# Running the low-weight product of the input projections as pairs of 64-row matmuls

## The chip, the cores and the metric

The kernel runs on one NeuronCore of one Trainium2 chip. The metric is the device time of one execution in microseconds (us); the time of a kernel is the median of several runs.

## The reference

A causal mixing of each token with its six predecessors is followed by two feed-forward layers. D is 192, the hidden width is 2048, and there are 2 x 4096 = 8192 tokens.

```python
w = exp(weight_gen - max); w = w / (sum(w) + 1e-9)      # 7 taps, 8 heads
attn = sum over k of w[..., k] * x shifted by 6 - k      # (8192, 192)
h = attn @ w_in;  x2 = (h * sigmoid(h)) @ w_out          # first layer
h = x2 @ w_in2                                           # second layer
P = a0 + a1*h + a2*h^2 + a3*h^3
Q = 1 + |b0|*|h| + |b1|*h^2
out = (P / (Q + 1e-6)) @ w_out2
```

## The kernel before

The tokens are cut into 16 blocks of 512 (NT). The hidden width is cut into 8 steps (STEPS) of two 128-column tiles. For each block b and step i, TensorE computes the input projection of layer 1 (`in1`), its output projection (`out1`), and the same for layer 2 of an earlier block (`in2`, `out2`). The hidden tile of a step lies in PSUM as `h1` or `h2`, two banks of 512 columns, one for each of the two tiles (index q).

The input projections keep float32 precision with float32r operands: x and the weights are each split into a high and a low part. The 192 input rows are 128 rows ("a") and a tail of 64 rows ("b"). For the tail, `xb_hl` holds x's high part in partitions 0 to 63 and its low part in partitions 64 to 127, and `win_b_hi` and `win_b_lo` hold the 64 rows of the weights' high and low part twice, once in each half. `in_proj` (line 322) runs five products, each for q = 0 and 1, with 128 rows and 512 columns: a high x high, weights low x high, weights high x low, and the tail's x high and low with the weights' high part and then with their low part.

The splits are made once for each block and layer. ScalarE writes the high parts (`split_hi`, line 471: one copy of 128 x 512 and two of 64 x 256), VectorE subtracts to get the low parts (`split_lo`, line 615). The x of layer 1 is split at step 7 of the block before, the x of layer 2 at step 0 of the block after.

The order of the work is written out by hand for each engine (the functions named `body` and `alone`); semaphores join the engines, and each engine works through its own list in order. In a step of the steady part TensorE runs `out1`, `out2`, then `in1` of the next step and `in2`. At step 7 of a block `transpose_x1` of the next block comes ahead of these. `in2` writes `h2`, so it waits until VectorE has read the earlier step's `h2` to the end (`numerator_end`, line 639, semaphore `s_num`). That reader follows ScalarE's `square` (484), `slope` (492) and `scaled_abs` (503), and VectorE's `numerator_start` (631). `square` frees nothing by itself; it starts when `in2` is through. At step 7 ScalarE's list has `split_hi` of the next block first and `square` behind it. In the last block there is no `in1` left and `alone` runs.

Of the kernel before, what the change touches and what calls it, by code (L numbers as in the profile page):

```python
# [5 lines left out]
def causal_mix_then_two_ffn_kernel(  # L6
# [18 lines left out]
    fp32 = mybir.dt.float32  # L25
    fp32r = mybir.dt.float32r
    ALU = mybir.AluOpType
    ACT = mybir.ActivationFunctionType
    X = mybir.AxisListType.X

    P = 128
# [8 lines left out]
    NT = J * P  # L40
    HALO = K - 1
    ROWS = J + HALO
    DB = D - P
# [12 lines left out]
    with ctx:  # L56
        def sb(name, shape, dt=fp32):
            return ctx.enter_context(nc.sbuf_tensor(name, shape, dt))
# [4 lines left out]
        def sem(name):  # L63
            return ctx.enter_context(nc.semaphore(name))


        win_a_hi = [sb(f"win{n}_a_hi", [P, F], fp32r) for n in (1, 2)]
        win_a_lo = [sb(f"win{n}_a_lo", [P, F], fp32r) for n in (1, 2)]
        win_b_hi = [sb(f"win{n}_b_hi", [P, F], fp32r) for n in (1, 2)]
        win_b_lo = [sb(f"win{n}_b_lo", [P, F], fp32r) for n in (1, 2)]  # L70
        wout = [sb(f"wout{n}", [P, FT, D]) for n in (1, 2)]

        xa_hi = [sb(f"x{n}_a_hi", [P, NT], fp32r) for n in (1, 2)]
        xa_lo = [sb(f"x{n}_a_lo", [P, NT], fp32r) for n in (1, 2)]
        xb_hl = [sb(f"x{n}_b_hl", [P, NT], fp32r) for n in (1, 2)]
        tap_stat = sb("tap_stat", [P, TPP, H])


# [44 lines left out]
        s_t1 = sem("s_t1")  # L123
        s_x1_hi = sem("s_x1_hi")
        s_x1_lo = sem("s_x1_lo")
        s_in1 = sem("s_in1")
        s_silu = sem("s_silu")
        s_out1 = sem("s_out1")
# [1 line left out]
        s_t2 = sem("s_t2")  # L130
        s_x2_hi = sem("s_x2_hi")
        s_x2_lo = sem("s_x2_lo")
        s_in2 = sem("s_in2")
        s_sq = sem("s_sq")
        s_lin = sem("s_lin")
# [39 lines left out]
        def only1(b):  # L175

            return isinstance(b, int) and b == 0
# [15 lines left out]
        def hidden1(b, i):  # L193
            return h2 if only1(b) and i % 2 else h1

        def hidden2(b, i):
            return y2 if borrows_y2(b, i) else h1 if only2(b) and i % 2 == 0 else h2
# [9 lines left out]
        def tail_in(psum, q):  # L207

            return psum[q * DB:(q + 1) * DB, 1, 0:NT // 2].rearrange("p (c n) -> p c n", n=P)

        def tail(b_hl, part, q):

            return b_hl[part * DB:(part + 1) * DB, :].rearrange("p (c q n) -> p c q n", q=2, n=P)[:, :, q, :]

        def x1_psum(b):

            return y2 if only1(b) else h1
# [93 lines left out]
        def _(pe):  # L311
# [7 lines left out]
                    last = nc.tensor.transpose(dst[:, 1, c * P:(c + 1) * P], src[:, c, P:P + 2 * DB], ident[:, :])  # L319
                last.then_inc(done, 1)  # L320

            def in_proj(n, h, i, done, split=None):


                pairs = [(win_a_hi[n], xa_hi[n]), (win_a_lo[n], xa_hi[n]), (win_a_hi[n], xa_lo[n]),
                         (win_b_hi[n], xb_hl[n]), (win_b_lo[n], xb_hl[n])]
                for c, (w, v) in enumerate(pairs):
                    if split and c in (0, 2, 3):
                        hi, lo, b = split
                        if c == 0:  # L330
                            pe.wait_ge(hi, b * 3 + 1)
                        elif c == 2:
                            pe.wait_ge(lo, b * 3 + 1)
                        else:
                            pe.wait_ge(hi, b * 3 + 3)
                            pe.wait_ge(lo, b * 3 + 3)
                    for q in range(2):
                        f = 2 * i + q
                        last = nc.tensor.matmul(h[:, q, :], w[:, f * P:(f + 1) * P], v[:, :],  # L339
                                                start=(c == 0), stop=(c == len(pairs) - 1))  # L340
                last.then_inc(done, 1)

            def out_proj(n, y, g, i, done, halves=None):
# [18 lines left out]
            def in1(b, i):  # L362
                if only1(b):
                    pe.wait_ge(s_win_lo, win_lo_count(i))
                if i == 0 and not only1(b):
                    pe.wait_ge(s_x1_hi, b * 3 + 3)
                    pe.wait_ge(s_x1_lo, b * 3 + 3)
                elif only1(b):
                    when(pe, s_silu, i - 1)
                else:  # L370
                    pe.wait_ge(s_silu, b * STEPS + i)
                in_proj(0, hidden1(b, i), i, s_in1, (s_x1_hi, s_x1_lo, b) if i == 0 and only1(b) else None)

            def out1(b, i):
                pe.wait_ge(s_silu, b * STEPS + i + 1)
# [9 lines left out]
            def in2(b, i):  # L385
                if only1(b) and i == 0:
                    pe.wait_ge(s_silu, STEPS)
                    pe.wait_ge(s_win_hi, 4)
                    pe.wait_ge(s_win_lo, 2 * len(WIN_CUTS[0]) + 2 * len(WIN_CUTS[1]))
                if only2(b) and i == 0:  # L390
                    pe.wait_ge(s_silu, NB * STEPS)
                elif late(b) and i == LAG:
                    pe.wait_ge(s_y2s, b)
                elif only2(b) or borrows_y2(b, i) or borrows_y2(b, i - 1):
                    when(pe, s_num, b * STEPS + i - 1)
                else:
                    when(pe, s_num, b * STEPS + i)
                in_proj(1, hidden2(b, i), i, s_in2, (s_x2_hi, s_x2_lo, b) if i == 0 else None)

            def out2(b, i):  # L400
                pe.wait_ge(s_g2, b * STEPS + i + 1)
# [66 lines left out]

        @block.scalar
        def _(act):  # L470
            def split_hi(psum, a_hi, b_hl, b, transposed, done):

                act.wait_ge(transposed, b + 1)
                nc.scalar.activation(a_hi[:, :], psum[:, 0, :], ACT.Copy).then_inc(done, 1)
                for q in range(2):
                    nc.scalar.activation(tail(b_hl, 0, q), tail_in(psum, q), ACT.Copy).then_inc(done, 1)

            def silu(b, i):
                m = b * STEPS + i
# [67 lines left out]
            def body(b):  # L547
                first = isinstance(b, int) and b == 0
                for i in range(STEPS):
                    if i == STEPS - 1 and have(b + 1):  # L550
                        split_hi(h1, xa_hi[0], xb_hl[0], b + 1, s_t1, s_x1_hi)
                    if i == STEPS - 1 and have(b - 2):
                        act.wait_ge(s_stored, 16 * (b - 1))
                    if i > 0 and have(b - 1):
                        square(b - 1, i - 1)
                        slope(b - 1, i - 1)
                        scaled_abs(b - 1, i - 1)
                    if i == 0 and have(b - 2):
                        square(b - 2, STEPS - 1)
                        slope(b - 2, STEPS - 1)  # L560
                        scaled_abs(b - 2, STEPS - 1)
                    if i == 0:
                        silu(b, 0)
                    if i == 0 and have(b - 1):
                        split_hi(y1, xa_hi[1], xb_hl[1], b - 1, s_t2, s_x2_hi)
                    if i % 2 == 1 and not (late(b - 1) and i == STEPS - 1):
                        estimate(pair(b - 1, i - 1))
                    if i == LAG - 1 and have(b - 2):
                        drain_y2(b - 2)
                    if first and i == STEPS - 1:  # L570
                        act.wait_ge(s_coefs, 2)
                    if first and i == 2:
                        taps_exp(2)
                    if first and i == 4:
                        split_win_hi(1)
                    if i < STEPS - 1 and have(b):
                        silu(b, i + 1)

            def alone(b):


                estimate([(b - 1, STEPS - 3)])

                act.wait_ge(s_out1, (b + 1) * STEPS)
                y = y1[:, :, 0:2 * D].rearrange("p c (q d) -> p c q d", d=D)
                nc.scalar.activation(heads(y1s[:, :, :]), y[:, :, :, 0:P], ACT.Copy).then_inc(s_y1s, 1)
                nc.scalar.activation(tails(y1s[:, :, :]), y[:, :, :, P:D], ACT.Copy).then_inc(s_y1s, 1)
                root(b - 1, STEPS - 2)
                split_hi(y1, xa_hi[1], xb_hl[1], b, s_t2, s_x2_hi)
                root_squared(b - 1, STEPS - 2)  # L590
                before = (b - 1, STEPS - 1)
                square(*before)
                scaled_abs(*before)
                slope(*before)
                for i in range(STEPS):
                    square(b, i)
                    scaled_abs(b, i)
                    slope(b, i)
                    if i == 0:
                        estimate([before])  # L600
                    estimate([(b, i)])
                drain_y2(b - 1)
                drain_y2(b)
# [1 line left out]
            taps_exp(0)  # L605
            act.wait_ge(s_const, 1)
            split_win_hi(0)
            split_hi(x1_psum(0), xa_hi[0], xb_hl[0], 0, s_t1, s_x1_hi)
            taps_exp(1)
            iterations(act, body)  # L610
            alone(NB - 1)
# [255 lines left out]
```

## Time and profile before

| what | value |
|---|---|
| time, median of 3 runs (lowest to highest) | 1326.1 us (1324.23 to 1329.01) |
| span of the profiled execution (the page gives no other time for it) | 1327.3 us |
| TensorE (PE) busy | 1284.5 us, 97% |
| TensorE's weight loads (PEld) busy | 1170.4 us, 88% |
| VectorE (DVE) busy | 1193.9 us, 90% |
| ScalarE (ACT) busy | 1009.5 us, 76% |

The span is that of one execution under the profiler, and all row times are from it. Busy shares are of the span. Matmuls overlap each other and their recorded ends are modelled, so the cost of one in a row of many is the distance between starts.

### The profile page before, as it was taken

To read this page: it belongs to the slowest core of one execution; us is meant where nothing else is said; L and a number is where in the kernel's file an instruction comes from. 1 tells how busy PE (TensorE), PEld (TensorE's weight loads), DVE (VectorE), ACT (ScalarE), POOL (GpSimd) and SP (SyncE) were. 2 spreads that over 40 slices of the span, in tenths; PEclk is the share of its full clock that TensorE was granted. 3 is DMA by queue.
4 is the path that set the end of the run, shared out by engine and by line. 5 is a ranking of instruction groups with operands and counts; after the bars stand their busy time and mean duration, and the time that the engine had idled before them with its cause. 6 is when DMAs were issued, how large, how long until landed. Compare 5 with 4: busy or idle time off the path is not lost.

```text
span 1327.3 us, 18041 instructions
## 1 busy us (share of the span) xinstructions
PE 1284.5 (97%) x6848; PEld 1170.4 (88%) x6848; DVE 1193.9 (90%) x1149; ACT 1009.5 (76%) x1012; POOL 1.7 (0%) x8
## 2 busy tenths in 40 slices
PE   2999999999999999999999999999999999999888
PEld 2888999999999999999999999999999999999777
DVE  6979898989989899898999989899898999987997
ACT  3467877877877877877877877877877877878975
POOL 0000000000000000000000000000000000000000
PEclk9999999999999999999999999999999999999989
DMA  9400000000000000000000000000000000000000
GB/s 255 106 6 4 28 12 30 12 30 0 12 30 12 30 0 12 30 12 30 12 30 0 12 30 12 30 0 13 28 12 30 12 30 0 12 0 13 1 0 24
DMA packets 10373, 31.46 MB, mean 24 GB/s; under 512 B 1013, under 2 KB 5491, under 8 KB 9713
## 3 DMA queue, kind: packets, MB, share of 16 engines
q1 hardware_dynamic: 10352, 31.19, 7.6%
q8 instruction: 13, 0.21, 0.1%
q14 instruction: 8, 0.06, 0.0%
HBM read 24.89 MB, written 6.29 MB: 23 GB/s over the span
## 4 chain that ended last, share of the span: by engine, by line
PE 92%; ACT 3%; DVE 2%; issue 1%; DMA 1%; SPq 0%; DVEq 0%; ACTq 0%
PE y L350 48%; PE h L339 42%; DMA num<-in_moe_w_in_dram 1%; DVE den L654 1%; PE y L317 1%; PE h L317 0%; ACT inv L515 0%; ACT L482 0%; DVE num L637 0%; ACT num L500 0%; PE y L339 0%; ACT g L482 0%; DVE den L661 0%; DVE num L645 0%; PE y L319 0%
## 5 line engine op out<-in xcount | busy, mean ns | idle before, releaser
L350 PE MATMUL y<-wout,g 128*128 128x192 f32 x2048 | 353.6, 326 | 1.5 <-ACT g L482 1.5
L350 PEld LDWEIGHTS y<-wout,g 128*128 128x128 f32 x2048 | 338.0, 190 | 10.7 <-ACT g L482 1.9
L350 PE MATMUL y<-wout,num 128*128 128x192 f32 x1920 | 331.7, 326 | 1.7 <-DVE num L673 1.5
L350 PEld LDWEIGHTS y<-wout,num 128*128 128x128 f32 x1920 | 315.2, 190 | 2.4 <-DVE num L673 1.8
L482 ACT ACTIVATE g<-h 128x1024 f32<-128x1024 f32 x128 | 131.4, 1027 | 168.1 <-PE h L339 161.7
L637 DVE TENSOR_TENSOR num<-num,sq 128x1024 f32<-128x1024 f32 x128 | 156.4, 1222 | 68.2 <-ACT num L500 68.2
L339 PE MATMUL h<-x_a_hi,win_a_hi 128*128 128x512 f32 x504 | 176.8, 432 | 11.1 <-DVE num L645 6.0
L490 ACT ACTIVATE sq<-h 128x1024 f32<-128x1024 f32 x124 | 126.7, 1022 | 66.5 <-PE h L339 66.0
L661 DVE SCALAR_TENSOR_TENSOR den<-den,inv 128x1024 f32<-128x1024 f32 x127 | 150.0, 1218 | 27.7 <-ACT inv L520 27.7
L654 DVE SCALAR_TENSOR_TENSOR den<-sq,babs,den 128x1024 f32<-128x1024 f32 x128 | 163.6, 1278 | 1.7 <-ACT den L507 1.2
L645 DVE SCALAR_TENSOR_TENSOR num<-h,aneg,num 128x1024 f32<-128x1024 f32 x124 | 158.9, 1282 | 3.0
L339 PE MATMUL h<-x_a_hi,win_a_lo 128*128 128x512 f32 x504 | 157.4, 394 | 0.0
L339 PE MATMUL h<-x_b_hl,win_b_hi 128*128 128x512 f32 x504 | 156.9, 393 | 0.3 <-DVE x_b_hl L621 0.3
L339 PE MATMUL h<-x_a_lo,win_a_hi 128*128 128x512 f32 x504 | 156.8, 392 | 0.0
L339 PE MATMUL h<-x_b_hl,win_b_lo 128*128 128x512 f32 x504 | 156.8, 392 | 0.0
L500 ACT ACTIVATE num<-h,aneg 128x1024 f32<-128x1024 f32 x124 | 149.1, 1203 | 1.6 <-PE y L350 1.6
L666 DVE SCALAR_TENSOR_TENSOR den<-den,inv 128x1024 f32<-128x1024 f32 x127 | 149.8, 1217 | 0.1
L515 ACT ACTIVATE inv<-den,q0col 128x1024 f32<-128x1024 f32 x128 | 141.2, 1146 | 8.9 <-DVE den L654 8.2
L673 DVE SCALAR_TENSOR_TENSOR num<-num,aneg,den 128x1024 f32<-128x1024 f32 x119 | 147.5, 1278 | 0.0
L507 ACT ACTIVATE den<-h,babs 128x1024 f32<-128x1024 f32 x124 | 138.6, 1117 | 0.0
L520 ACT ACTIVATE inv<-inv 128x1024 f32<-128x1024 f32 x128 | 128.2, 1045 | 0.3
L699 DVE TENSOR_TENSOR late_g<-late_g 128x768 f32<-128x768 f32 x112 | 104.3, 955 | 13.5 <-DMA late_g<-in_x_dram 5.7
(82 smaller groups left out, 1043.3 us busy)
## 6 DMA issues: line engine op xcount, KB each, us to landing
late_g<-in_x_dram SPq DMA_DIRECT2D x14, 960.0 KB
out_dram<-y2s SPq DMA_DIRECT2D x15, 384.0 KB, 2.3
wout<-in_moe_w_out_dram SPq DMA_DIRECT2D x2, 1536.0 KB, 22.7
late_g<-in_weight_gen_dram SPq DMA_DIRECT2D x1, 1568.0 KB, 23.5
num<-in_moe_w_in_dram SPq DMA_DIRECT2D x1, 1024.0 KB, 10.6
num<-in_moe_w_in_dram SPq DMA_DIRECT2D x2, 512.0 KB, 14.7
den<-in_moe_w_in_dram SPq DMA_DIRECT2D x1, 1024.0 KB, 11.9
den<-in_moe_w_in_dram SPq DMA_DIRECT2D x2, 512.0 KB, 17.4
```

The costliest lines, as they stand in the source:

```text
L339: last = nc.tensor.matmul(h[:, q, :], w[:, f * P:(f + 1) * P], v[:, :], start=(c == 0), stop=(c == len(pairs) - 1))
L350: last = nc.tensor.matmul(y[:, j // 2, (j % 2) * D:(j % 2 + 1) * D], g[:, q * NT + j * P:q * NT + (j + 1) * P], wout[n][:, f, :], start=(f ...
L482: nc.scalar.activation(g1[:, i % 2, :], flat(hidden1(b, i)), ACT.Silu).then_inc(s_silu, 1)
L500: nc.scalar.activation(num[:, i % 4, :], flat(hidden2(b, i)), ACT.Identity, bias=aneg[:, 2:3], scale=aneg[:, 3:4]).then_inc(s_lin, 1)
L507: nc.scalar.activation(den[:, i % 4, :], flat(hidden2(b, i)), ACT.Abs, scale=babs[:, 0:1])\
L515: nc.scalar.activation(inv[:, i % 2, :], den[:, i % 4, :], ACT.Abs_reciprocal_sqrt, bias=q0col[:, :]).then_inc(s_root, 1)
L637: nc.vector.tensor_tensor(u, u, sq[:, i % 2, :], ALU.mult).then_inc(s_m1, 1)
L645: nc.vector.scalar_tensor_tensor(u, flat(hidden2(b, i)), aneg[:, 1:2], u, ALU.mult, ALU.add)\
L654: nc.vector.scalar_tensor_tensor(v, sq[:, i % 2, :], babs[:, 1:2], v, ALU.mult, ALU.add)\
L661: nc.vector.scalar_tensor_tensor(v, v, Q0, inv[:, i % 2, :], ALU.add, ALU.mult).then_inc(s_t, 1)
L666: nc.vector.scalar_tensor_tensor(v, v, 2.0, inv[:, i % 2, :], ALU.subtract, ALU.mult).then_inc(s_r, 1)
L673: nc.vector.scalar_tensor_tensor(gate2(b, i), num[:, i % 4, :], aneg[:, 0:1], den[:, i % 4, :], ALU.add, ALU.mult).then_inc(s_g2, 1)
```

## The change

The product of x's tail with the weights' low part is cut to x's high part times the weights' low part: 64 rows. The product of the two low parts, which the 128-row form also added, is no longer computed. For q = 0 the matmul takes partitions 0 to 63 (x high from `xb_hl`), for q = 1 partitions 64 to 127, where a new tile `xb_hi` holds a second copy of x's high tail. `split_hi` makes that copy with one more ScalarE operation of 64 x 512, behind a wait for its own tail copies, and a new semaphore (`s_x1_low`, `s_x2_low`) tells TensorE. In `in1`, and in `in2` of step 0, the pair comes last; in `in2` of the other steps it comes first, so that it follows the pair of `in1`.

```diff
+        xb_hi = [sb(f"x{n}_b_hi", [P, NT], fp32r) for n in (1, 2)]
...
-            def in_proj(n, h, i, done, split=None):
-                pairs = [(win_a_hi[n], xa_hi[n]), (win_a_lo[n], xa_hi[n]), (win_a_hi[n], xa_lo[n]),
-                         (win_b_hi[n], xb_hl[n]), (win_b_lo[n], xb_hl[n])]
-                for c, (w, v) in enumerate(pairs):
+            def in_proj(n, h, i, done, low_first, split=None):
+                full = [(win_a_hi[n], xa_hi[n]), (win_a_lo[n], xa_hi[n]), (win_a_hi[n], xa_lo[n]),
+                        (win_b_hi[n], xb_hl[n])]
+                low = [(slice(0, DB), xb_hl[n]), (slice(DB, 2 * DB), xb_hi[n])]
+
+                def tails_by_low(start, stop):
+                    for q, (rows, v) in enumerate(low):
+                        f = 2 * i + q
+                        last = nc.tensor.matmul(h[:, q, :], win_b_lo[n][rows, f * P:(f + 1) * P], v[rows, :],
+                                                start=start, stop=stop)
+                    return last
+
+                if low_first:
+                    tails_by_low(True, False)
+                for c, (w, v) in enumerate(full):
...
-                                                start=(c == 0), stop=(c == len(pairs) - 1))
+                                                start=(c == 0 and not low_first), stop=(c == len(full) - 1 and low_first))
+                if not low_first:
+                    if split:
+                        pe.wait_ge(low_done, b + 1)
+                    last = tails_by_low(False, True)
...
+                    pe.wait_ge(s_x1_low, b + 1)
...
-                in_proj(0, hidden1(b, i), i, s_in1, (s_x1_hi, s_x1_lo, b) if i == 0 and only1(b) else None)
+                in_proj(0, hidden1(b, i), i, s_in1, False,
+                        (s_x1_hi, s_x1_lo, s_x1_low, b) if i == 0 and only1(b) else None)
...
-                in_proj(1, hidden2(b, i), i, s_in2, (s_x2_hi, s_x2_lo, b) if i == 0 else None)
+                in_proj(1, hidden2(b, i), i, s_in2, i > 0, (s_x2_hi, s_x2_lo, s_x2_low, b) if i == 0 else None)
...
-            def split_hi(psum, a_hi, b_hl, b, transposed, done):
+            def split_hi(psum, a_hi, b_hl, b_hi, b, transposed, done, low_done):
...
+                act.wait_ge(done, b * 3 + 3)
+                nc.scalar.activation(b_hi[DB:2 * DB, :], b_hl[0:DB, :].bitcast(fp32), ACT.Copy).then_inc(low_done, 1)
```

## Rows read from the trace of the kernel before

**Rows 1.** The page, part 1: span, and busy time of the engines.
```profile
span 1327.3 us, 18041 instructions
PE 1284.5 (97%) x6848; PEld 1170.4 (88%) x6848; DVE 1193.9 (90%) x1149; ACT 1009.5 (76%) x1012; POOL 1.7 (0%) x8
```

**Rows 2.** The page, part 4: the chain that ended last.
```profile
PE 92%; ACT 3%; DVE 2%; issue 1%; DMA 1%; SPq 0%; DVEq 0%; ACTq 0%
PE y L350 48%; PE h L339 42%; DMA num<-in_moe_w_in_dram 1%; DVE den L654 1%; PE y L317 1%; PE h L317 0%; ACT inv L515 0%; ACT L482 0%; DVE num L637 0%; ACT num L500 0%; PE y L339 0%; ACT g L482 0%; DVE den L661 0%; DVE num L645 0%; PE y L319 0%
```

**Rows 3.** Busy time by stretch: one steady block (stretch, length, engines, PEclk, DMA).
```profile
611.00:690.00 79.00, 79.00 (x425) 72.24 (x425) 72.16 (x70) 62.67 (x63) 0.00 (x0) 1.00 0.04 16
```

**Rows 4.** Timeline of TensorE, one step (start, length, engine, line, operation, count).
```profile
638.30 0.62 PE L339 MATMUL h<-x_b_hl,win_b_lo 128*128 128x512 f32 x2
638.75 0.61 PE L339 MATMUL h<-x_a_hi,win_a_hi 128*128 128x512 f32 x2
...
641.02 2.76 PE L350 MATMUL y<-wout,g 128*128 128x192 f32 x16
643.62 2.76 PE L350 MATMUL y<-wout,num 128*128 128x192 f32 x16
...
650.77 0.32 PE L350 MATMUL y<-wout,g 128*128 128x192 f32 x1
```

**Rows 5.** Groups by line and form (count | busy us, mean ns | idle before).
```profile
L339 PE MATMUL h<-x_b_hl,win_b_lo 128*128 128x512 f32 x504 | 156.8, 392 | 0.0
...
L520 ACT ACTIVATE inv<-inv 128x1024 f32<-128x1024 f32 x128 | 128.2, 1045 | 0.3
...
L476 ACT ACTIVATE x_b_hl<-h 64x256 fp32r<-64x256 f32 x30 | 11.2, 374 | 0.4
...
L474 ACT ACTIVATE x_a_hi<-h 128x512 fp32r<-128x512 f32 x15 | 8.9, 597 | 26.6 <-PE h L319 26.6
```

**Rows 6.** Timeline of TensorE, the transposes at the end of a block.
```profile
610.16 0.60 PE L317 MATMUL h<-ident,late_g 128*128 128x128 f32 x4
610.60 0.38 PE L319 MATMUL h<-ident,late_g 128*128 128x128 f32 x2
610.82 2.77 PE L350 MATMUL y<-wout,g 128*128 128x192 f32 x16
```

**Rows 7.** Timeline of TensorE's weight loads, the same step as rows 4.
```profile
638.08 0.41 PEld L339 LDWEIGHTS h<-x_b_hl,win_b_lo 128*128 128x128 f32 x2
...
638.53 0.41 PEld L339 LDWEIGHTS h<-x_a_hi,win_a_hi 128*128 128x128 f32 x2
```

**Rows 8.** Timelines of ScalarE, VectorE, weight loads and TensorE, end of a block.
```profile
611.02 0.60 ACT L474 ACTIVATE x_a_hi<-h 128x512 fp32r<-128x512 f32 x1 [1.90 <-PE h L319]
611.51 0.77 ACT L476 ACTIVATE x_b_hl<-h 64x256 fp32r<-64x256 f32 x2
612.31 1.02 ACT L490 ACTIVATE sq<-h 128x1024 f32<-128x1024 f32 x1
...
616.98 1.28 DVE L645 SCALAR_TENSOR_TENSOR num<-h,aneg,num 128x1024 f32<-128x1024 f32 x1
...
618.32 0.30 PEld L339 LDWEIGHTS h<-x_a_hi,win_a_hi 128*128 128x128 f32 x2 [0.27 <-DVE num L645]
...
618.66 0.39 PE L339 MATMUL h<-x_a_hi,win_a_hi 128*128 128x512 f32 x1
```

**Rows 9.** Timeline, the step in which ScalarE drains y2.
```profile
665.89 1.28 DVE L645 SCALAR_TENSOR_TENSOR num<-h,aneg,num 128x1024 f32<-128x1024 f32 x1
...
667.99 0.39 PE L339 MATMUL h<-x_a_hi,win_a_hi 128*128 128x512 f32 x1
```

**Rows 10.** Timeline of TensorE, the last block.
```profile
1260.26 0.72 PE L339 MATMUL h<-x_a_hi,win_a_hi 128*128 128x512 f32 x2 [1.03 <-DVE num L645]
...
1266.05 0.73 PE L339 MATMUL h<-x_a_hi,win_a_hi 128*128 128x512 f32 x2 [0.61 <-DVE num L645]
...
1273.04 1.22 PE L339 MATMUL h<-x_a_hi,win_a_hi 128*128 128x512 f32 x2 [4.40 <-DVE num L645]
```

More of the change, by code:

```diff
@@ L125, in causal_mix_then_two_ffn_kernel @@
         s_x1_lo = sem("s_x1_lo")
+        s_x1_low = sem("s_x1_low")
         s_in1 = sem("s_in1")
@@ L132, in causal_mix_then_two_ffn_kernel @@
         s_x2_lo = sem("s_x2_lo")
+        s_x2_low = sem("s_x2_low")
         s_in2 = sem("s_in2")
@@ L320, in transpose_in @@
                 last.then_inc(done, 1)
-            def in_proj(n, h, i, done, split=None):
-                pairs = [(win_a_hi[n], xa_hi[n]), (win_a_lo[n], xa_hi[n]), (win_a_hi[n], xa_lo[n]),
-                         (win_b_hi[n], xb_hl[n]), (win_b_lo[n], xb_hl[n])]
-                for c, (w, v) in enumerate(pairs):
+            def in_proj(n, h, i, done, low_first, split=None):
[11 more added lines that the diff above has]
+                for c, (w, v) in enumerate(full):
                     if split and c in (0, 2, 3):
-                        hi, lo, b = split
+                        hi, lo, low_done, b = split
                         if c == 0:
@@ L550, in body @@
                     if i == STEPS - 1 and have(b + 1):
-                        split_hi(h1, xa_hi[0], xb_hl[0], b + 1, s_t1, s_x1_hi)
+                        split_hi(h1, xa_hi[0], xb_hl[0], xb_hi[0], b + 1, s_t1, s_x1_hi, s_x1_low)
                     if i == STEPS - 1 and have(b - 2):
@@ L564, in body @@
                     if i == 0 and have(b - 1):
-                        split_hi(y1, xa_hi[1], xb_hl[1], b - 1, s_t2, s_x2_hi)
+                        split_hi(y1, xa_hi[1], xb_hl[1], xb_hi[1], b - 1, s_t2, s_x2_hi, s_x2_low)
                     if i % 2 == 1 and not (late(b - 1) and i == STEPS - 1):
@@ L588, in alone @@
                 root(b - 1, STEPS - 2)
-                split_hi(y1, xa_hi[1], xb_hl[1], b, s_t2, s_x2_hi)
+                split_hi(y1, xa_hi[1], xb_hl[1], xb_hi[1], b, s_t2, s_x2_hi, s_x2_low)
                 root_squared(b - 1, STEPS - 2)
@@ L607, in _ @@
             split_win_hi(0)
-            split_hi(x1_psum(0), xa_hi[0], xb_hl[0], 0, s_t1, s_x1_hi)
+            split_hi(x1_psum(0), xa_hi[0], xb_hl[0], xb_hi[0], 0, s_t1, s_x1_hi, s_x1_low)
             taps_exp(1)
```

## The prediction

> **What bounds the kernel now.** I read the page first, from the top. TensorE is busy for 97% of the span and VectorE for 90%, and a busy TensorE need not be one at its limit, so the share alone decides nothing [rows 1]. The chain of waits is next: the reader is to see that 92% of it is TensorE, shared by the output projections and the input projections, with hardly a wait between [rows 2]. The windows give the same for one steady block: in 79 us TensorE never rests at a full granted clock (1.00), VectorE works 72.2 and ScalarE 62.7 [rows 3]. So the steady part is TensorE's instruction stream, and what it saves there comes off the time unless VectorE (slack about 7 us a block) or a chain of waits takes over.
>
> What one matmul costs is read from starts, not from its duration, because successive ones overlap. In the timeline the five pairs of one input projection start 0.45 to 0.46 us apart, and the ten of them fill 638.75 to 641.02 [rows 4]: 0.227 us each, though each is recorded as 0.392 us long [rows 5]. So 0.165 us of the record lies behind the start of its successor; that number comes back below. The output projections put out 16 in 2.60 us (641.02 to 643.62) [rows 4], 0.162 us each. A step is 20 x 0.227 + 32 x 0.162 = 9.75 us, which is the distance from the first output projection at 641.02 to the next at 650.77 [rows 4]. The arithmetic closes without any idle time.
>
> **The change part by part.** There are 16 blocks x 8 steps x 2 projections = 256 input projections. In each, two full matmuls of 512 columns (win_b_lo) become two of 64 rows. They write different halves of h and use different halves of the array.
>
> *The matmuls.* The trace of before has no matmul of under 128 rows, so the price of a pair is bounded. If both halves run side by side, a pair takes one slot, 0.227 us in place of 0.455: 256 x 0.227 = 58.2 us less. If the second starts when the first is through, the saving is 0.
>
> Between the ends stands the weight load. The transposes show what a load of 128 columns can take at most: six of them, each with its own load, start within 0.66 us [rows 6], so a load fits in 0.11 us. Loads run one ahead: the two for win_b_lo begin at 638.08, and those for the next projection at 638.53, each pair 0.22 us ahead of its matmuls [rows 4, 7]. If the lower half's load is issued only when the upper half's matmul starts, the lower trails by 0.11 us. Two pairs in a row then take 2 x 0.227 + 0.11 = 0.565 instead of 0.910 us and save 0.345; a pair by itself takes 0.337 instead of 0.455 and saves 0.118.
>
> By the new order the pair of in1 stands last and that of the following in2 first, for every step but a block's first. That makes 15 x 7 - 1 = 104 double regions (the last block's step 7 has no in1), and 256 - 208 = 48 single ones. Saving with the trailing half: 104 x 0.345 + 48 x 0.118 = 41.5 us. I take this value, because loads one ahead is what the row nearest to it shows; 58.2 us stays the upper end.
>
> *A rule against it.* The rows hold no change of row height, so they cannot show whether one is free. What an emptying of the array would cost is worked out from rows: the 0.165 us still under way, and then a load that nothing covers, 0.11 us. (The wait at 618.32 shows such a load: the load starts there, the second matmul at 618.66, so by its 0.227 the first began to stream at about 618.43 [rows 8].) The Trainium skill ("TensorEngine Tiling (Array Packing)", section Key Properties) says that a change of the tiling mode, as opposed to the tile, drains TensorE; no run here shows it yet. On the other side the skill ("TensorE: Matmul & The Clock Gate", Part 3) has matmuls on different row groups start about 4 ns apart. By that alone the sum would be the upper end.
>
> *The copy on ScalarE.* Each split gains a wait for ScalarE's own tail copies and one copy of 64 x 512 from SBUF to SBUF. A 128 x 512 copy out of PSUM is 0.597 us, a 64 x 256 tail 0.374, and a 128 x 1024 operation from SBUF to SBUF 1.045 [rows 5]; the copy after the 128 x 512 one starts 0.49 us behind it [rows 8]. I take 0.5 plus 0.1 for the wait, 0.6 us, with 0.4 and 0.8 as ends. Busy time matters little: 2 x 0.6 us a block against 16 us of ScalarE's idle time in 79 [rows 3].
>
> Place matters more. At the end of a block ScalarE splits x1 of the next block (611.02), and behind it in the queue stands the Square of h2 (612.31). From that hang the slope, VectorE's product, the denominator and the numerator's end (616.98 to 618.26), and only then may in2 write h2 again. The load there waits 0.27 us already, as rows 8 show; it is the steady block's only wait of TensorE. So the copy's 0.6 us is fully exposed, and in1, which gets shorter just ahead of that wait, gains nothing there either. This is a block boundary with both products, bodies 1 to 14: 14 x (0.6 + 0.118) = 10.1 us lost (11.6 with the full saving). The other split, of x2, has cover: TensorE then has in1 and the first eight matmuls of in2 ahead of it, some 4 us, and the chain of splits takes 2. The new wait before in1 of the next block is covered by the 5.2 us of output projections behind the transposes [rows 4].
>
> *Other waits that come closer.* In the steps where ScalarE also drains y2, the numerator's end starts at 665.89, is done 1.28 later, and in2 starts at 667.99 [rows 9]: 0.82 us to spare. Two steps of shortened TensorE work take 0.46 to 0.68 from that, so it holds, barely. VectorE's 72.2 us stand against a block of 79.6 less about 1.9, 93%; I book 1 us for small stalls. In the last block TensorE waits for VectorE anyway [rows 10], so its eight single regions give nothing: 0.9 us off.
>
> *Sum.* 41.5 - 10.1 - 0.9 - 1 = 29.5 us. The profiled execution spans 1327.3 us and the page shows no other time for it; it is 1.2 us above the median of 1326.1. 1327.3 - 29.5 = 1297.8, and 1296.6 on the median's scale: I say 1297.
>
> **The rivals.** All are on the span less 1.2.
>
> *Nothing trails.* Both loads are ready ahead. 58.2 - 11.6 - 1.8 - 1 = 43.8 us less: 1282. For it: a load's 0.11 us fits twice into a slot of 0.227. Against it: loads show no more than one ahead.
>
> *The halves take turns.* The change then does not do what it says. No saving, and the copy costs 14 x 0.6 = 8.4 us: 1335, slower. For it: nothing in the trace shows two matmuls at once.
>
> *Each change of height empties the array.* This is the other side by one mechanism, at 104 x 2 + 48 x 2 = 304 places. At 0.165 us it takes 50.2 of the 58.2 us, the copy takes the rest, and the time stays at 1326. At 0.275 us it takes 83.6: 25.4 us worse from TensorE, about 7 from the copy, 1358. It decides from (58.2 - 8.4) / 304 = 0.164 us a change; above that the kernel is slower. For it stands the skill's rule of the drain. Against it: transposes, float32r and float32 matmuls follow one another in the trace without a gap (641.02, 610.16) [rows 4, 6], but all have 128 rows, so this is weak.
>
> *Small costs of the change of height.* With 0.05 us at 304 places, 15 us less is saved: about 1312, still faster.
>
> **How the numbers follow.** Trailing half 0.30, nothing trails 0.20, small costs 0.07: faster 0.57. Emptying at its lower price, where gain and loss cancel: same 0.11. Taking turns 0.10 and emptying with an exposed load 0.22: slower 0.32. Within 0.3% is 4 us, about what three runs from 1324.2 to 1329.0 can tell. The trailing case by itself runs from 1288 to 1307 (the copy 0.4 to 0.8 us, stalls on VectorE 0 to 6 us). The range reaches down to 1278, the full pair with the cheap copy, and up to 1353, which leaves out the upper part of the emptying case.
>
> **What would show it.** The pair's starts in the timeline: 0 to 0.02 us apart (nothing trails), about 0.11 (trailing), 0.227 (turns). The distance from the last matmul of 128 rows to the first of 64, and back: 0.227 if the change is free, 0.39 or more if the array empties. The step, 9.75 us before: 9.41 trailing, 9.29 at best, above 9.75 if emptying wins. At the block boundary the load's wait for the numerator: from 0.27 to about 1 us, with the new copy between the tail copies and Square. If that wait stays at 0.3, the copy was cheaper than I think; if VectorE's releases end TensorE's waits inside the block as well, its 93% was too full. The likeliest error is the price of changing the height, of which no row speaks.

## The result and the profile after

The changed kernel takes 1342.3 us (median of 4 runs, 1341.5 to 1347.0) against 1325.4 for the kernel before on the same chip: a ratio of 1.0136, 95% interval 1.0114 to 1.0158. The forecast was 1297. The profiled execution spans 1341.2 us, 13.9 more than before.

The page of the changed kernel, parts 1 and 4, the lines that answer to [rows 1, 2]:

```profile
span 1341.2 us, 18112 instructions
PE 1292.8 (96%) x6848; PEld 1104.3 (82%) x6848; DVE 1193.8 (89%) x1149; ACT 1030.2 (77%) x1044; POOL 1.7 (0%) x8
...
PE 82%; DVE 8%; ACT 5%; issue 4%; DMA 1%; SPq 0%; ACTq 0%; DVEq 0%
```

The reader is to see that the same 6848 matmuls are there and that the chain's entry issue has grown from 1% [rows 2] to 4%: a share of the span in which an engine waits for nothing that the profile shows. Its place is in the waits of the weight loads (waiter, releaser: us in total, times, longest):

```profile
PEld h L336 <- issue: 52.9, 149, 0.7
PEld h L354 <- issue: 42.8, 126, 1.0
...
PEld h L336 <- DVE num L668: 19.3, 17, 4.9
```

L336 is the 64-row matmul, L354 the 128-row one. The same view before, where L339 is the matmul of the input projections:

```profile
PEld h L339 <- DVE num L645: 10.8, 17, 4.8
...
PEld h L339 <- issue: 2.0, 3, 1.0
```

Before, such waits added up to 2.0 us at the input projections. Now the loads stand idle 149 times ahead of a pair and 126 times behind one, about 0.35 us each. That is idle time of the loads and not yet TensorE's loss, which the timeline below gives. The last line of the first view answers to the wait of 10.8 us in 17 times before.

TensorE's timeline over the end of one in1 and the start of the in2 behind it (start, length, operation, count):

```profile
643.66 0.62 PE L354 MATMUL h<-x_a_lo,win_a_hi 128*128 128x512 f32 x2
644.12 0.62 PE L354 MATMUL h<-x_b_hl,win_b_hi 128*128 128x512 f32 x2
644.67 0.50 PE L336 MATMUL h<-x_b_hl,win_b_lo 64*128 64x512 f32 x1
644.68 0.50 PE L336 MATMUL h<-x_b_hi,win_b_lo 64*128 64x512 f32 x1
645.01 0.39 PE L336 MATMUL h<-x_b_hl,win_b_lo 64*128 64x512 f32 x1
645.01 0.39 PE L336 MATMUL h<-x_b_hi,win_b_lo 64*128 64x512 f32 x1
645.34 0.73 PE L354 MATMUL h<-x_a_hi,win_a_hi 128*128 128x512 f32 x2
645.91 0.62 PE L354 MATMUL h<-x_a_hi,win_a_lo 128*128 128x512 f32 x2
```

and its weight loads in the same stretch:

```profile
643.89 0.42 PEld L354 LDWEIGHTS h<-x_b_hl,win_b_hi 128*128 128x128 f32 x2
644.67 0.18 PEld L336 LDWEIGHTS h<-x_b_hl,win_b_lo 64*128 64x128 f32 x1 [0.36 <-issue]
644.68 0.18 PEld L336 LDWEIGHTS h<-x_b_hi,win_b_lo 64*128 64x128 f32 x1
644.78 0.19 PEld L336 LDWEIGHTS h<-x_b_hl,win_b_lo 64*128 64x128 f32 x1
644.78 0.19 PEld L336 LDWEIGHTS h<-x_b_hi,win_b_lo 64*128 64x128 f32 x1
645.34 0.30 PEld L354 LDWEIGHTS h<-x_a_hi,win_a_hi 128*128 128x128 f32 x2 [0.37 <-issue]
```

The two halves start within 0.01 us of each other: the pair does share a slot. The price is at its two ends. The last 128-row matmul starts at 644.35 (half of the pair at 644.12), so its slot ends at 644.58. The pair's loads begin only at 644.67, 0.09 us later, though earlier loads ran one matmul ahead [rows 4, 7]. Nothing covers them: the second pair starts at 645.01, so by a slot of 0.227 the first began to stream at 644.78, 0.11 us behind its load. The loads of the second pair, of the same height, do run ahead (644.78). At the other end the second pair's slot is over at 645.24, the load of 128 rows begins at 645.34, and by the pair at 645.91 the first full matmul streams from 645.455. From 644.58 to 645.455 is 0.88 us for four matmuls that took 0.91 before. Two slots of 0.227 leave 0.42, or 0.21 for each change of height.

What reaches the time is read from whole steps, from one output projection to the next. Four steps with such a region in the changed kernel:

```profile
647.28 2.76 PE L369 MATMUL y<-wout,g 128*128 128x192 f32 x16
...
684.83 0.63 PE L354 MATMUL h<-x_a_hi,win_a_lo 128*128 128x512 f32 x2
...
686.22 2.76 PE L369 MATMUL y<-wout,g 128*128 128x192 f32 x16
```

and the end of four steps before, which begin at 641.02 [rows 4]:

```profile
680.01 2.76 PE L350 MATMUL y<-wout,g 128*128 128x192 f32 x16
```

A step takes 9.735 us against 9.748. So a double region gains 0.01 us and not the 0.03 to 0.04 that the rows inside it suggest; by the step its two changes cost 0.44 us, 0.22 each. The other 0.03 us lie behind the region: the six full matmuls from 684.83 to 686.22 stand 0.232 us apart, where it was 0.227. The double regions break even, and the loss comes from elsewhere.

The block boundary, ScalarE, VectorE, TensorE and its weight load (to hold beside [rows 8]):

```profile
616.19 0.60 ACT L495 ACTIVATE x_a_hi<-h 128x512 fp32r<-128x512 f32 x1 [1.91 <-PE h L322]
616.69 0.77 ACT L497 ACTIVATE x_b_hl<-h 64x256 fp32r<-64x256 f32 x2
617.49 0.63 ACT L499 ACTIVATE x_b_hi<-x_b_hl 64x512 fp32r<-64x512 f32 x1
618.14 1.02 ACT L513 ACTIVATE sq<-h 128x1024 f32<-128x1024 f32 x1
...
622.82 1.28 DVE L668 SCALAR_TENSOR_TENSOR num<-h,aneg,num 128x1024 f32<-128x1024 f32 x1
...
615.99 2.77 PE L369 MATMUL y<-wout,g 128*128 128x192 f32 x16
...
624.16 0.49 PE L336 MATMUL h<-x_b_hl,win_b_lo 64*128 64x512 f32 x1 [0.53 <-DVE num L668]
...
624.15 0.18 PEld L336 LDWEIGHTS h<-x_b_hl,win_b_lo 64*128 64x128 f32 x1 [0.84 <-DVE num L668]
```

The copy stands between the tail copies and Square, as the prediction said, and takes 0.63 us. The load's wait for the numerator is 0.84 us, where it was 0.27 [rows 8]. From the first output projection (615.99) to the start of in2 (its two loads at 624.15 and 624.16, streaming 0.11 later) is 8.28 us; before it was 610.82 to 618.43, 7.61. That is 0.67 us a boundary.

The length of a block is read from the two last transposes of each, here of the four blocks between 500 and 840 us (shortest, median and longest in ns, then the first and the last start), after and before:

```profile
L322 PE MATMUL h<-ident,late_g x8: 272/272/273, 535.2 to 777.1; 128*128 128x128 f32 x8
L319 PE MATMUL h<-ident,late_g x8: 272/272/273, 531.0 to 769.9; 128*128 128x128 f32 x8
```

The two last transposes of a block start 0.11 us apart; the first of one block starts at 535.2 and the second, three blocks on, at 777.1, so a block is (241.9 - 0.11) / 3 = 80.60 us. Before it was 79.60 (531.0 and 769.9). A block's 1.0 us more is 0.67 at the boundary and two single regions at about 0.2 each (0.227 and the 0.42 of two changes, in place of 0.455), less a little from the double ones. Fourteen such blocks make the 13.9 us.

### The profile page after: what moved, and what is told of

It is laid out like the page before. It is cut to its first block, busy times and chain, and to the rows that moved or that the text cites. A ratio compares the mean times of both kernels' runs of the same rounds, so it can differ in the third digit from the quotient of the medians.

```text
span 1341.2 us, 18112 instructions
## 1 busy us (share of the span) xinstructions
PE 1292.8 (96%) x6848; PEld 1104.3 (82%) x6848; DVE 1193.8 (89%) x1149; ACT 1030.2 (77%) x1044; POOL 1.7 (0%) x8
## 4 chain that ended last, share of the span: by engine, by line
PE 82%; DVE 8%; ACT 5%; issue 4%; DMA 1%; SPq 0%; ACTq 0%; DVEq 0%
PE y L369 41%; PE h L354 33%; PE h L336 6%; DVE den L677 2%; ACT num L523 2%; DVE num L668 2%; DVE num L660 1%; DMA late_g<-in_x_dram 1%; ACT x_b_hl L497 1%; DVE late_g L722 1%; PE y L320 1%; PE h L320 1%; ACT inv L538 0%; DVE late_g L730 0%; ACT g L505 0%
## 5 line engine op out<-in xcount | busy, mean ns | idle before, releaser
L354 PE MATMUL h<-x_a_hi,win_a_hi 128*128 128x512 f32 x504 | 188.7, 456 | 4.7 <-ACT g L505 3.0
L668 DVE SCALAR_TENSOR_TENSOR num<-h,aneg,num 128x1024 f32<-128x1024 f32 x124 | 159.0, 1282 | 3.0
L354 PE MATMUL h<-x_a_hi,win_a_lo 128*128 128x512 f32 x504 | 158.6, 396 | 0.0
L354 PE MATMUL h<-x_b_hl,win_b_hi 128*128 128x512 f32 x504 | 157.4, 394 | 0.3 <-DVE x_b_hl L644 0.3
L354 PE MATMUL h<-x_a_lo,win_a_hi 128*128 128x512 f32 x504 | 157.6, 394 | 0.0
L354 PEld LDWEIGHTS h<-x_a_hi,win_a_hi 128*128 128x128 f32 x504 | 81.6, 190 | 48.1 <-issue 42.2
L336 PE MATMUL h<-x_b_hl,win_b_lo 64*128 64x512 f32 x252 | 103.4, 465 | 13.9 <-DVE num L668 13.9
```

The source lines that it names most:

```text
L336: last = nc.tensor.matmul(h[:, q, :], win_b_lo[n][rows, f * P:(f + 1) * P], v[rows, :], start=start, stop=stop)
L668: nc.vector.scalar_tensor_tensor(u, flat(hidden2(b, i)), aneg[:, 1:2], u, ALU.mult, ALU.add)\
```

## The experiments

Theory H (for height) is the one read above: each change between 128 and 64 rows costs TensorE about 0.21 us, and the copy comes on top. Rival C lays the loss on the copy, rival P on the 64-row matmuls themselves. Ratios are to the kernel before on the same chip, whose median was 1326.1 to 1327.3 us.

**The copy alone**, in the kernel before:

```diff
...
+                act.wait_ge(done, b * 3 + 3)
+                nc.scalar.activation(b_hi[DB:2 * DB, :], b_hl[0:DB, :].bitcast(fp32), ACT.Copy).then_inc(low_done, 1)
...
```

> The kernel before with ScalarE's wait and copy of 64 x 512 in each split, and no change on TensorE. Theory H (each change between 128 and 64 rows costs TensorE about 0.21 us, 0.10 until the array is empty and 0.11 for an uncovered load; the pair itself shares one slot; the copy comes on top at the block boundary): 14 boundaries x 0.67 us = 9 us, 1335. Rival C (the copy makes the loss, the pairs neither lose nor win): 1342. Rival P (64-row matmuls are slow in themselves, wherever they stand): 1335 too.

Measured 1334.8 us, ratio 1.0056 (1.0030 to 1.0081). A block is 80.23 us (533.3 and 774.1), 0.63 more than before. The copy costs what H says, and about half of the loss; C in its strong form falls.

**The pairs without the copy:**

```diff
-                low = [(slice(0, DB), xb_hl[n]), (slice(DB, 2 * DB), xb_hi[n])]
+                low = [(slice(0, DB), xb_hl[n]), (slice(DB, 2 * DB), xb_hl[n])]
...
-                act.wait_ge(done, b * 3 + 3)
-                nc.scalar.activation(b_hi[DB:2 * DB, :], b_hl[0:DB, :].bitcast(fp32), ACT.Copy).then_inc(low_done, 1)
```

> The changed kernel without the copy and its waits; the lower half multiplies x's low tail with the low weights in place of x's high tail, so that product is another one. H: 1342 less 9, about 1333. C: 1325 or less. P: 1333.

Measured 1332.4 us, ratio 1.0037 (1.0014 to 1.0060): the pairs by themselves lose a little and win nothing. The two shares, 0.56% and 0.37%, add up to most of the change's 1.36%, within the intervals. By the profiles it is closer: a block is 79.86 us here (531.5 and 771.2), 0.26 more than before, and with the copy's 0.63 that is 0.9 of the 1.0.

**The pairs apart**, the most telling run:

```diff
-                in_proj(1, hidden2(b, i), i, s_in2, i > 0, (s_x2_hi, s_x2_lo, s_x2_low, b) if i == 0 else None)
+                in_proj(1, hidden2(b, i), i, s_in2, False, (s_x2_hi, s_x2_lo, s_x2_low, b) if i == 0 else None)
```

> The changed kernel with the pair last in every projection, so that the pairs of in1 and in2 no longer stand side by side: 104 double regions become 208 single ones, 208 more changes of height, the same 64-row matmuls. H: 208 x 0.21 = 44 us more, about 1386. C and P: no more than the changed kernel, 1342.

Measured 1375.5 us, ratio 1.0372 (1.0320 to 1.0424). The same matmuls in another order cost 33 us more than in the changed kernel. Neither C nor P has a reason for that. It is less than the 44 expected. A single region in its timeline:

```profile
651.48 0.61 PE L354 MATMUL h<-x_b_hl,win_b_hi 128*128 128x512 f32 x2
652.03 0.50 PE L336 MATMUL h<-x_b_hl,win_b_lo 64*128 64x512 f32 x1
652.03 0.50 PE L336 MATMUL h<-x_b_hi,win_b_lo 64*128 64x512 f32 x1
652.46 2.87 PE L369 MATMUL y<-wout,g 128*128 128x192 f32 x16
655.16 2.76 PE L369 MATMUL y<-wout,num 128*128 128x192 f32 x16
```

The last full slot ends at 651.93 and the output projections stream from 652.56 (655.16 less the 2.60 us of sixteen), 0.63 us for a pair, of which 0.40 are the two changes: again 0.20 each. The block is 82.93 us (547.9 and 796.8), 2.33 longer than in the changed kernel, where seven steps at 0.4 would make 2.8. The step at the boundary gives little, since TensorE waits there anyway.

**More pairs, no more changes of height:**

```diff
...
+                def tails_by_high():
+                    for _ in range(2):
+                        for q, rows in enumerate((slice(0, DB), slice(DB, 2 * DB))):
+                            f = 2 * i + q
+                            nc.tensor.matmul(h[:, q, :], win_b_hi[n][rows, f * P:(f + 1) * P], xb_hl[n][rows, :],
+                                             start=False, stop=False)
...
```

> The changed kernel with the tail's product with the high weights as pairs too, right beside the pair: two 128-row matmuls become two pairs of 64 rows, the same slots and the same number of changes of height. The lower and the upper half each repeat their own product, so the sum of the tail is another one. H: 1342, within 5 us. P: 512 more pairs at 0.1 us or more over a slot, 1390 or more. C: 1342.

Measured 1341.6 us, ratio 1.0106 (1.0059 to 1.0153), the time of the changed kernel. Its region of six pairs:

```profile
644.39 0.73 PE L335 MATMUL h<-x_b_hl,win_b_hi 64*128 64x512 f32 x4
644.96 0.39 PE L342 MATMUL h<-x_b_hl,win_b_lo 64*128 64x512 f32 x1
644.96 0.62 PE L342 MATMUL h<-x_b_hi,win_b_lo 64*128 64x512 f32 x2
645.19 0.39 PE L342 MATMUL h<-x_b_hl,win_b_lo 64*128 64x512 f32 x1
645.42 0.62 PE L335 MATMUL h<-x_b_hl,win_b_hi 64*128 64x512 f32 x4
645.98 0.73 PE L358 MATMUL h<-x_a_hi,win_a_hi 128*128 128x512 f32 x2
```

Two pairs (x4) start at 644.39 and the next pair at 644.96; the two pairs at 644.96 and 645.19 take 0.46 together up to 645.42, a slot each. P falls: inside the region 64-row matmuls cost a slot a pair.

**Both matmuls on the upper half:**

```diff
-                low = [(slice(0, DB), xb_hl[n]), (slice(DB, 2 * DB), xb_hi[n])]
+                low = [(slice(0, DB), xb_hl[n]), (slice(0, DB), xb_hl[n])]
...
```

> The run without the copy, with both matmuls of 64 rows on the upper half of the array. If the two halves share a slot in the changed kernel, as H says, this costs one slot more in each of 256 projections, 58 us over that run's 1333: about 1390. If they take turns there too, nothing changes: 1333.

Measured 1388.9 us, ratio 1.0466 (1.0421 to 1.0511), 56 us over the run without the copy. Without the second half each projection pays the slot again: the halves of the changed kernel work at the same time. A step with a double region is 10.21 us here (output projections at 666.83 and 677.04), two slots over 9.735 and a little more, so the changes of height are still paid: their price does not come from two halves at work.

**The copy later:**

```diff
...
                         scaled_abs(b - 1, i - 1)
+                    if i == STEPS - 1 and have(b + 1):
+                        copy_hi(xb_hl[0], xb_hi[0], b + 1, s_x1_hi, s_x1_low)
...
```

> The changed kernel with the copy for layer 1 put behind ScalarE's three reads of h2 at the block boundary, and TensorE's wait for it put directly ahead of the pair. H: the boundary's 9 us come back, 1333. C: 1325. If ScalarE's later place lengthens another chain: 1336 to 1342.

Measured 1336.4 us, ratio 1.0073 (1.0052 to 1.0094). Some 6 us come back, not 9. The wait at the boundary is gone (9.9 us of loads behind the numerator, 19.3 in the changed kernel, 10.8 before), but the waits have a new line:

```profile
PEld h L336 <- DVE num L674: 9.9, 17, 4.9
PEld y L320 <- DVE y1s L658: 7.4, 15, 1.5
```

At the new place the copy delays ScalarE's root estimates, VectorE's refinement waits for those, and behind it stands VectorE's copy of y1 for the transposes of x2: 7.4 us in 15 blocks. The refinement's wait and the transposes' wait at one boundary of this run, and the refinement's wait in the changed kernel:

```profile
623.85 2.36 DVE L690 SCALAR_TENSOR_TENSOR den<-den,inv 128x1024 f32<-128x1024 f32 x2 [2.31 <-ACT inv L547]
...
629.47 0.42 PEld L320 LDWEIGHTS y<-ident,y1s 128*128 128x128 f32 x4 [0.42 <-DVE y1s L658]
```

```profile
625.75 1.23 DVE L684 SCALAR_TENSOR_TENSOR den<-den,inv 128x1024 f32<-128x1024 f32 x1 [1.65 <-ACT inv L543]
```

**Pairs only in the double regions:**

```diff
...
+            def paired1(b, i):
+                return i != 1 and not only1(b) and not (only_1st(b) and i == 0)
...
+            def paired2(b, i):
+                return i > 0 and not only2(b) and not (late(b) and i == STEPS - 1)
...
```

> Pairs only where those of in1 and in2 stand side by side (103 double regions), the 128-row form everywhere else, and the copy for layer 1 behind ScalarE's reads of h2. H: a double region saves 0.91 - 0.87 = 0.04 us and the copy is covered: 4 us less than before, about 1322. C: 1325 or less. If the change of height costs more than its rows show: 1326 or more.

Measured 1330.4 us, ratio 1.0017 (0.9994 to 1.0040): not to be told from before. The same wait for y1 stands in its waits (7.3 us in 15), which would account for most of the difference from the 1322 expected. The rest would be the 0.04 us for each double region, of which the steps of the changed kernel show 0.01: 103 of them gain about 1 us and not 4. A block is 79.80 us (529.0 and 768.5), 0.2 more than before.

**One slot less without a change of height:**

```diff
-                    for q in range(2):
+                    for q in range(1 if c == 4 else 2):
...
```

> The kernel before without the second of the two matmuls of the tail with the low weights; that product is left out for every second tile, no 64-row matmul, no copy. It shows what one slot less in each projection is worth when no change of height is paid. By the steps of the prediction: 256 x 0.227 = 58 less the boundary's 3, the last block's 2 and 1 for stalls, 1273. If VectorE or another wait takes the place: 1290 or more.

Measured 1285.3 us, ratio 0.9685 (0.9644 to 0.9726): 42 us less, neither 54 nor a standstill. Where the other 12 went stands in its windows (one block: stretch, length, PE, PEld, DVE, ACT, POOL, PEclk, DMA) and waits:

```profile
664.80:741.50 76.70, 76.41 (x412) 69.67 (x412) 72.52 (x72) 62.73 (x63) 0.00 (x0) 1.00 0.05 18
```

```profile
PEld h L339 <- DVE num L645: 17.2, 30, 5.1
...
PEld h L317 <- DVE late_g L715: 8.5, 13, 0.7
```

VectorE is busy for 95% of the block, and at the end of it the transposes of x1 now wait for the mixing on VectorE (13 times; none in the steady blocks before), while the wait for the numerator grows from 10.8 to 17.2 us. A block is 76.7 us, 2.9 less than before.

**Six double regions, and the copies in idle time:**

```diff
...
+            def paired1(b, i):
+                return i > 1 and not only1(b)
...
+            def paired2(b, i):
+                return 0 < i < STEPS - 1 and not only2(b)
...
                         split_hi(y1, xa_hi[1], xb_hl[1], b - 1, s_t2, s_x2_hi)
+                        copy_hi(1, b - 1, s_x2_hi, s_x2_low)
+                        copy_hi(0, b, s_x1_hi, s_x1_low)
...
```

> Pairs only in the six double regions of a block's steps 1 to 6, the 128-row form at the block's two ends, and both copies in ScalarE's idle time after the split of x2. H: 90 double regions save 0.04 us each and neither copy is on a chain: 3.6 us less than before. If the late copy was not what held up the run with doubles only: no less than before. C: 3 us or more less.

Measured 1323.7 us, ratio 0.9968 (0.9947 to 0.9989): faster than before by 0.3%, if barely. In its one profiled execution a block is 79.50 us (534.1 and 772.7) against 79.60, and the wait for y1 is gone from the steady blocks. It is the only version with pairs that gains. Its profile shows 0.10 us a block, some 1.5 us in all and less than half of the 3.6 expected; that the medians differ by 3.0 is not explained by the rows. So it shows that pairs can be run without a loss, and hardly more.

## Why the prediction was wrong, point by point

*What bounds the kernel* was right: one slot in each projection freed without other cost is worth 42 us.

*The pair's price* was right at one end: the halves share a slot. They do not trail by a load (0.01 us, not 0.11), so the chosen value erred even there; loads on the two halves start together.

*The step that failed* is "I take this value". The sum of 41.5 us priced the change of height at nothing, because no row of before held one, and gave its price to a rival with a chance of 0.22. That rival was what happened, between its two prices: 0.21 us, of which the uncovered load is the 0.11 worked out from the boundary's wait, and the time before that load 0.10, where I had put the matmul's whole tail of 0.165. With 0.21 the prediction's own sum is 304 x 0.21 = 64 us against 58.2, plus 8.4 for the copy: 14 us more than before, and 13.9 is what the spans differ by. That they meet so closely is luck in part: with the 0.22 of the steps for the 208 changes of the double regions the sum gives 16, and it takes nothing off for the last block, where TensorE waits for VectorE anyway [rows 10]. The threshold of 0.164 was right and was passed. The range held 1342 only because it reached into this rival. The rule of the Trainium skill ("TensorEngine Tiling (Array Packing)", Key Properties: changing the mode drains, changing the tile does not) agrees with these rows on both counts, the second by the pairs in a row of the run with more pairs. The Trainium skill's figure of about 4 ns between tiles ("TensorE: Matmul & The Clock Gate", Part 3) agrees with the 0 to 0.01 us seen here.

*The signs it named*: the pair's starts are 0.00 to 0.01 us apart, so nothing trails. From the last matmul of 128 rows to the first of 64 it is 0.43 us (644.35 to 644.78) and back 0.44 (645.01 to 645.455), over the 0.39 that was to mark an emptying. The step is 9.735, a little under the 9.75 that was to mark a loss: the double regions only break even. The price of the height took the gain away, and the loss itself is the copy at the boundary and the single regions.

I had called the evidence against it weak, and it was: transposes and float32 matmuls all have 128 rows and say nothing about height.

*The copy on ScalarE* was right in mechanism and size: 0.67 us a boundary for 0.6, the run with it alone 8.6 us by the medians.

*VectorE's share* was mis-sized: 1 us was booked for small stalls, and the run with half the product left out lost some 12 more. It played no part in the result, since no time was saved, but the forecast of 1282 for a pair at no other cost was out of reach as well: that run, which has no copy either, took 1285.3.

*The arithmetic* has small slips, none of which moves the result: 20 x 0.227 + 32 x 0.162 is 9.72 and not 9.75, 256 x 0.227 is 58.1, and the copy's ends and the stalls named for the trailing case give 1293 to 1305 and not 1288 to 1307.

What stays open: how much of the 0.10 us is waiting for the array to empty and how much the decision to load, which no run here separates; and why the full matmuls behind a region stand a little further apart.

## What to carry to other kernels

Packing two short contractions onto the two halves of the array pays per region, not per matmul: here a region cost 0.42 to 0.44 us to enter and leave, nearly two slots of 0.227, so one that saves a single slot loses and one that saves two breaks even, and regions should be made long and few before they are counted. A cost that no row of the profile shows deserves the weight of its unknown price, above all where it is paid hundreds of times. And the operand that a packing needs has a place in some queue: look at what stands behind it there.

## What the runs showed of the hardware that was not expected

Weight loads ran ahead of the running matmul through every mix of float32r, float32 and transposes, but not across a change between 128 and 64 rows: 0.09 to 0.10 us after the slot's end until the load starts, 0.11 until the matmul streams, in both directions, and with the same sum (0.40 for the two changes) where output projections follow the pair. Within a region the two halves load and multiply at the same time (loads at 644.67 and 644.68, matmuls at 645.01 and 645.01).
